# Long convolution and two mixture-of-experts layers: sums issued right behind the products, the filter's last layer in two passes, another warm-up, and 91 instead of 96 columns per place in the routing stage

**Profile.** How to read it: one execution, slowest core, us unless ns; L and a number is a source line. 1 busy time by engine, 2 the same in 40 slices (tenths; PEclk the granted TensorE clock), 3 DMA queues, 4 the chain that set the end, 5 groups by cost and what they waited for, 6 DMA issues and landing times. The chain is left out here.

```text
span 2050.2 us, 34634 instructions
## 1 busy us (share of the span) xinstructions
PE 1843.9 (90%) x9508; PEld 1547.3 (75%) x9508; DVE 1242.7 (61%) x3396; ACT 1001.2 (49%) x2185; POOL 583.7 (28%) x603
## 2 busy tenths in 40 slices
PE   8789988989989619999999999993999999999986
PEld 6665576559989517888888888893788888888886
DVE  1668776754767716777777777764555555555542
ACT  3563376432333305555555555551555555555543
POOL 0000000002777750333333333334033333333323
PEclk9899999987888759999999999996999999999998
DMA  4858694767999747777777777683666665665682
GB/s 142 218 140 254 202 235 141 214 186 216 323 301 319 241 155 272 239 250 255 250 253 252 247 252 254 242 326 119 245 232 207 225 234 207 225 234 207 229 308 110
DMA packets 193268, 469.51 MB, mean 229 GB/s; under 512 B 24691, under 2 KB 75455, under 8 KB 192792
## 3 DMA queue, kind: packets, MB, share of 16 engines
q1 hardware_dynamic: 163288, 412.13, 61.2%
q0 software_dynamic: 18688, 35.99, 4.9%
q10 hardware_dynamic: 11200, 20.26, 2.9%
HBM read 366.14 MB, written 105.28 MB: 230 GB/s over the span
## 5 line engine op out<-in xcount | busy, mean ns | idle before, releaser
L1306 DVE SCALAR_TENSOR_TENSOR m_hid<-m_pH,m_hid 128x512 fp32r<-128x512 f32 x784 | 540.9, 690 | 449.8 <-ACT m_hid L1241 443.9
L1241 ACT ACTIVATE m_hid<-m_pH 128x512 fp32r<-128x512 f32 x784 | 470.5, 600 | 534.4 <-PE m_pH L1164 534.4
L1162 PE MATMUL m_pH<-m_xT,m_w 128*128 128x512 f32 (+1 forms) x864 | 347.5, 402 | 7.8 <-DMA m_w<-halves 5.2
L1179 PE MATMUL m_pO<-m_hid,m_w 128*128 128x512 f32 (+1 forms) x864 | 323.0, 374 | 10.3 <-issue 10.3
L1381 POOL DMA_INDIRECT rows<-m_rows,m_idx x196 | 190.5, 972 | 476.9 <-ACT m_rows L1263 415.0
L1164 PE MATMUL m_pH<-m_xT,m_w 128*128 128x512 f32 (+1 forms) x864 | 323.3, 374 | 0.0
L1163 PE MATMUL m_pH<-m_xT,m_w 128*128 128x512 f32 (+1 forms) x864 | 322.5, 373 | 0.0
L1181 PE MATMUL m_pO<-m_hid,m_w 128*128 128x512 f32 (+1 forms) x864 | 321.5, 372 | 0.0
L1180 PE MATMUL m_pO<-m_hid,m_w 128*128 128x512 f32 (+1 forms) x864 | 320.3, 371 | 0.0
L1385 POOL DMA_INDIRECT out_dram<-m_rows,m_token x196 | 190.4, 972 | 429.8 <-ACT m_rows L1263 367.9
L1000 POOL DMA_INDIRECT rows<-oi_rows,oi_idx x192 | 196.4, 1023 | 102.0 <-issue 92.7
(11 more groups left out here) (192 smaller groups left out, 2303.1 us busy)
## 6 DMA issues: line engine op xcount, KB each, us to landing
m_w<-halves SPq DMA_DIRECT2D x216, 1024.0 KB, 7.2
conv_stage<-in_inner_dram SPq DMA_DIRECT2D x92, 256.0 KB, 3.1
inner_back<-conv_stage SPq DMA_DIRECT2D x92, 256.0 KB, 3.1
oi_C<-inner_back SPq DMA_DIRECT2D x32, 728.0 KB
m_x<-rows SPq DMA_DIRECT2D x88, 264.0 KB, 2.7
halves<-m_parts SPq DMA_DIRECT2D x33, 512.0 KB, 9.5
halves<-oi_parts ACTq DMA_DIRECT2D x32, 512.0 KB
conv_stage<-in_x_dram SPq DMA_DIRECT2D x32, 384.0 KB, 6.9
```

The source lines that it names most:

```text
L1162: nc.tensor.matmul(out, high, xT[:, s % 2, 0, cols], start=True, stop=False, skip_group_check=skip)
L1179: nc.tensor.matmul(out, high, hid[:, s % 2, c, 0, cols], start=(c == 0 and t == 0), stop=False, skip_group_check=skip)
L1241: nc.scalar.activation(hid[:, s % 2, c, 0, 0:TILE], pH[:, c % HB, 0:TILE], ACT.Relu).then_inc(H_high, 1)
L1306: nc.vector.scalar_tensor_tensor(hid[:, s % 2, c, 1, 0:TILE], pH[:, c % HB, 0:TILE], 0.0, hid[:, s % 2, c, 0, 0:TILE].bitcast(F32), ALU.ma ...
```

**Starting point.**

| | us |
|---|---|
| median of 3 runs (2048.15, 2060.18, 2061.36) | 2060.18 |
| the profiled execution's own time | 2052.0 |
| its span, first to last instruction | 2050.2 |
| first `output` matmul of the filter's network | 10.60 |
| first matmul of the outer transform | 47.95 |
| first matmul of the inner transform, half 0 and half 1 | 138.72, 333.00 |
| TensorE's wait before the first and the last but one `inverse` of half 0 | 0.86, 1.60 |
| last work of the convolution; first of the inverse stage | 448.43, 452.06 |
| first scatter; end of the last scatter of the inverse stage | 490.42, 751.60 |
| loads of C for groups 4, 5, 6 (each follows the `outer` of two groups before) | 505.99, 517.78, 529.78 |
| first instruction of m1 | 753.82 |

**Computes.**

```python
def reference(...):
    # 1. long convolution, B=2, S=11456, D=128
    h_filt = (np.maximum(pos_emb @ w1, 0.0) @ w2) * np.exp(-0.01 * pos)[:, None]
    u = x * v
    Uf, Hf = np.fft.rfft(u, n=2 * S, axis=1), np.fft.rfft(h_filt, n=2 * S, axis=0)
    y = np.fft.irfft(Uf * Hf[None], n=2 * S, axis=1)[:, :S]
    x = (x * y).reshape(B * S, D)                      # 22912 tokens
    # 2. mixture of 8 experts with a per-modality bias; 3. the same without a bias
    logits = x @ w_gate + modality_bias[modality_id]
    e_idx = np.argmax(logits, axis=1)
    gate_w = softmax(logits)[np.arange(N), e_idx]
    for e in range(8):
        mask = e_idx == e
        out[mask] = gate_w[mask, None] * (np.maximum(x[mask] @ w1[e], 0.0) @ w2[e])
```

**Modification.**

1. `output` runs in two passes over the 16 groups: first the upper 64 channels (half 1), then the lower 64, with 128 moving columns per matmul instead of 256, one PSUM bank per group and pass (four banks in turn). `weighed` has a buffer for every group. ScalarE does one copy of 512 columns for each of the 32 turns. The stores of the upper channels' rows go by SP's queue, once the first pass's 16 copies are done.
2. `LEAD[0]` is 3 instead of 2.
3. VectorE does `combine(t)` right after `multiply(t)`.
4. The warm-up of the inverse stage is five matmuls of 384 columns with 128 rows on `consts`, which lies in SBUF already, instead of six of 288 columns with 91 rows on `inv`, and the wait for `inv` comes behind it.
5. In the inverse stage a row has J = 91 places instead of 96. 4 x 91 x 2 = 728 positions a group are 5 or 6 chunks of 128: 91 chunks in all instead of 96, and 182 scatters instead of 192. x1T is one long row for all groups, so a chunk can reach over a group's border; y is written into it and multiplied in place, and VectorE's wait for `gate` to have read an older buffer is gone. The router's scratch `tl`, `tl2`, `tv` lies in xT's memory, which is free by then. The unused last two columns of a group of five chunks carry the number NOWHERE, and `logits` is zeroed once by GpSimd.

```diff
-WARM = 6
+WARM = 5
...
-    LEAD = (2, 3)
+    LEAD = (3, 3)
...
             sp.dma_start(W[:, :], outer_d).then_inc(W_in, 16)
+            sp.wait_ge(h_copied, GROUPS)
+            for i in range(4):
+                at = CHUNKS_H + 2 * i
+                sp.dma_start(h_d[:, 2 * i * CD * ST:2 * (i + 1) * CD * ST],
+                             stage[0:JP, at:at + 2].rearrange("p c w -> p (c w)")).then_inc(h_stored[i], 16)
             for u in range(CHUNKS_U):
                 load_signals(0, u)
...
-            def output(i):
+            def output(half, i):
+                turn = (1 - half) * GROUPS + i
                 pe.wait_ge(win_done, i + 1)
-                if i >= 2:
-                    pe.wait_ge(h_copied, 2 * (i - 1))
+                if turn >= 4:
+                    pe.wait_ge(h_copied, turn - 3)
                 for t in range(GRP):
-                    last = nc.tensor.matmul(pA[0:JP, 1, i % 2 * 2 + t // 2, t % 2 * 2 * D:(t % 2 + 1) * 2 * D],
-                                            weighed[:, i % 2, t * JP:(t + 1) * JP], w2s, start=True, stop=True)
+                    last = nc.tensor.matmul(pA[0:JP, 1, turn % 4, t * 2 * HD:(t + 1) * 2 * HD],
+                                            weighed[:, i, t * JP:(t + 1) * JP],
+                                            w2s.rearrange("p (e d) -> p e d", e=2)[:, :, half * HD:(half + 1) * HD],
+                                            start=True, stop=True)
                 last.then_inc(h_ready, 1)
...
                 if i >= 2:
-                    output(i - 2)
+                    output(1, i - 2)
+            for i in range(GROUPS):
+                output(0, i)
...
-            act.wait_ge(h_copied, 2 * GROUPS)
-            for i in range(4):
-                at = CHUNKS_H + 2 * i
-                act.dma_start(h_d[:, 2 * i * CD * ST:2 * (i + 1) * CD * ST],
-                              stage[0:JP, at:at + 2].rearrange("p c w -> p (c w)")).then_inc(h_stored[i], 16)
+            for turn in range(2 * GROUPS):
+                half, i = 1 - turn // GROUPS, turn % GROUPS
+                act.wait_ge(h_ready, turn + 1)
+                nc.scalar.activation(
+                    h[:, half * HD:(half + 1) * HD, :, i * GRP:(i + 1) * GRP].rearrange("p d e t -> p e d t"),
+                    pA[0:JP, 1, turn % 4].rearrange("p (t e d) -> p e d t", t=GRP, e=2), ACT.Copy
+                    ).then_inc(h_copied, 1)
...
-                if i >= 2:
-                    dve.wait_ge(h_ready, i - 1)
-                nc.vector.scalar_tensor_tensor(weighed[:, i % 2], pA[:, 0, i % 2, 0:GC], 0.0, win[:, i],
+                nc.vector.scalar_tensor_tensor(weighed[:, i], pA[:, 0, i % 2, 0:GC], 0.0, win[:, i],
...
-                for t in range(T + 1):
-                    if t < T:
-                        multiply(half, t)
-                    if t >= 1:
-                        combine(half, t - 1)
+                for t in range(T):
+                    multiply(half, t)
+                    combine(half, t)
...
+GJ = GRP * J
+FIRST = [2 * GJ * i // 128 for i in range(GROUPS + 1)]
...
-                            last = nc.tensor.matmul(pY[:, half, eo, t * JP:(t + 1) * JP],
+                            last = nc.tensor.matmul(pY[:, half, eo, t * J:(t + 1) * J],
                                                     C[:, i % 2, half, eo, t, part * 128:(part + 1) * 128],
-                                                    inv[:, ((0, 1), (2, 0))[eo][part], :],
+                                                    inv[:, ((0, 1), (2, 0))[eo][part], 0:J],
...
-                for cc in range(CC):
-                    k = i * CC + cc
+                for k in range(FIRST[i], FIRST[i + 1]):
                     if k >= 2:
                         pe.wait_ge(G_read, 2 * (k - 1))
                     for half in range(2):
-                        last = nc.tensor.matmul(pG[:, cc % 2, half * 128:half * 128 + NG],
-                                                x1T[:, i % 2, half, cc * 128:(cc + 1) * 128], gates[:, half, :],
+                        last = nc.tensor.matmul(pG[:, k % 2, half * 128:half * 128 + NG],
+                                                x1T[:, half, k * 128:(k + 1) * 128], gates[:, half, :],
...
-                nc.tensor.matmul(pG[0:JP, 0, 0:3 * JP], inv[:, 0, :], inv[:, :, :].rearrange("k m j -> k (m j)"),
-                                 start=True, stop=True, skip_group_check=True)
+                nc.tensor.matmul(pG[:, 0, 0:3 * 128], consts[:, 0:128], consts[:, :], start=True, stop=True,
+                                 skip_group_check=True)
+            pe.wait_ge(inv_in, 16)
...
-                if i >= 1:
-                    dve.wait_ge(x1_done, 2 * (i - 1) + half + 1)
+                both = x1T[:, half, i * 2 * GJ:(i + 1) * 2 * GJ]
                 for m, op in enumerate((ALU.subtract, ALU.add)):
-                    nc.vector.tensor_tensor(y[:, half, m], pY[:, half, 0, 0:GC], odd[:, half], op).then_inc(y_done, 1)
+                    nc.vector.tensor_tensor(both[:, m * GJ:(m + 1) * GJ], pY[:, half, 0, 0:GJ], odd[:, half], op
+                                            ).then_inc(y_done, 1)
...
-                if i >= 2:
-                    dve.wait_ge(G_ready, CC * (i - 1))
-                nc.vector.tensor_tensor(x1T[:, i % 2, half], y[:, half].rearrange("p m c -> p (m c)"),
-                                        xT[:, i % 2, half].rearrange("p m c -> p (m c)"), ALU.mult
-                                        ).then_inc(x1_done, 1)
+                nc.vector.tensor_tensor(both, both, xT[:, i % 2, half], ALU.mult).then_inc(x1_done, 1)
...
             pool.memset(rows[:, :, :, TOKEN + 1:ROW], 0.0).then_inc(cleared, 1)
+            pool.memset(logits[:, :, :, :], 0.0).then_inc(cleared, 1)
...
-                for t in range(n):
+                for t in range(B * chunks(i)):
                     if ahead < GROUPS and t == n // 4:
                         pool.wait_ge(Y_ready, 2 * ahead + 1)
                     if ahead < GROUPS and t == 2 * n // 4:
-                        pool.wait_ge(G_ready, CC * (ahead - 1) + CC // 2)
+                        pool.wait_ge(G_ready, FIRST[ahead - 1] + chunks(ahead - 1) // 2)
                     if ahead < GROUPS and t == 3 * n // 4:
                         pool.wait_ge(Y_ready, 2 * ahead + 2)
```

More of the change, by code:

```diff
@@ L527, in __init__ @@
         self.ends_i = sb("ends_i", [128, E], I32)
[L528 to L529 removed]
+        if room is None:
+            room = sb("room", [128, 3 * E * ENTRIES])[:, :]
+        self.tl, self.tl2 = (room[:, i * E * ENTRIES:(i + 1) * E * ENTRIES].rearrange("p (t e) -> p t e", e=E)
+                             for i in range(2))
+        self.tv = room[:, 2 * E * ENTRIES:3 * E * ENTRIES].rearrange("p (i t) -> p i t", t=ENTRIES)
         self.wg = sb("wg", [D, E])
@@ L714 @@
 NG = 2 * HD + B * E
+GJ = GRP * J
+FIRST = [2 * GJ * i // 128 for i in range(GROUPS + 1)]
+assert FIRST[-1] * 128 == 2 * HS * J and all(b - a in (COLS // B - 1, COLS // B) for a, b in zip(FIRST, FIRST[1:]))
 def inverse_stage(nc, xT_d, c_d, mr_d, w_gate, route_d, consts, gates, numbers, mod_i, bias_s, rows_d, table,
                   weights, halves_d):
-    n, P = COLS, 128
-    CC = n // B
+    n = COLS
+    chunks = lambda i: FIRST[i + 1] - FIRST[i]
     with ExitStack() as ctx:
@@ L935, in copy_back @@
                     act.wait_ge(L_read, i - 1)
-                for cc in range(CC):
-                    act.wait_ge(G_ready, i * CC + cc + 1)
+                if i == 0:
+                    act.wait_ge(cleared, 2)
+                for k in range(FIRST[i], FIRST[i + 1]):
+                    cc = k - FIRST[i]
+                    act.wait_ge(G_ready, k + 1)
                     for half in range(2):
@@ L1004, in settle @@
             def settle(i):
-                pool.wait_ge(scattered[i % 4], 16 * n * (i // 4 + 1))
+                pool.wait_ge(scattered[i % 4], 16 * B * sum(chunks(m) for m in range(i % 4, i + 1, 4)))
                 pool.sem_inc(rows_free, 1)
@@ L1466, in tiles, with by_group_of_tokens, by_chunk_of_tokens @@
                      np.concatenate([np.full(BIG, ENTRIES), q])])
-def by_chunk_of_tokens(t):
-    t = by_group(t).reshape(B, GROUPS, COLS // B, 128)
-    return t.transpose(3, 1, 2, 0).reshape(128, GROUPS, COLS)
+def by_group_of_tokens(t):
+    t = t[..., :J]
+    return t.reshape(t.shape[:-2] + (GROUPS, GRP, J)).swapaxes(-4, -3)
+def by_chunk_of_tokens(t, missing):
+    t = by_group_of_tokens(t).reshape(B, FIRST[-1], 128)
+    out = np.full((128, GROUPS, COLS // B, B), missing, dtype=t.dtype)
+    for i in range(GROUPS):
+        out[:, i, :FIRST[i + 1] - FIRST[i]] = t[:, FIRST[i]:FIRST[i + 1]].transpose(2, 1, 0)
+    return out.reshape(128, GROUPS, COLS)
 def laid_out(inputs):
```

48 lines of the change are left out of this document (19 added, 29 removed).

**Predicted.** TensorE waits for signals early and limps in the inner transform; GpSimd's scatters set the inverse stage's end. 2052.0 - 14.8 - 28.5 - 10.6 - 9.9 = 1988.2, forecast as 1990 us; 8-in-10 range 1976 to 2012.

**Outcome.** New time over old: 0.9687, so faster.

The changed kernel takes 1992.26 us, the median of four runs (1989.81 to 1993.94), against 2058.3 us before: a ratio of 0.9687, with a 95% interval of 0.9651 to 0.9723. The forecast was 1990. The profiled execution took 1989.81 us with a span of 1988.0 (before 2052.0 and 2050.2), so the spans differ by 62.2 us. A second set of six runs of the same kernel has a median of 1993.33, a ratio of 0.9707 (0.9675 to 0.9739) and a profiled span of 1993.3.

A forecast was written before the change was run, and what follows sets the result against it.

The forecast's parts named there:

- The filter: Filter's network in two passes: 0.117 us a narrow record, outer transform starting at 50.2 instead of 47.95, 2.3 later.
- The first signals and LEAD 3: Outer transform before the first `forward`: earlier stores and longer lead bring that `forward` to 123.9 from 138.72, gain 14.8.
- Sums behind their products: Inner transform: VectorE's new order cuts the step to 2.15 us, gain 28.5, bounds 0 to 31.
- 4 at the ends: Ends of the inner transform's halves: waits of 0.86 and 1.60 before single `inverse` removed, taken as 4 us.
- the six buffers cover the bursts: Inner transform, half 0: DMA share rises to 0.96, close to full, but six buffers cover bursts.
- Scatters: Inverse stage after group 0: 172 scatters instead of 180 at 1.323 us each, gain 10.6.
- Start of the stage: Inverse stage: full clock before `outer` and five `gate` chunks bring the first scatter 9.9 us earlier; 2.3 if clock stays low.
- Low clock in `outer`: Inverse stage: the clock does not rise in the warm-up or falls again in `outer`, 1998 us; chance 25%.
- Narrow matmul: Filter: 128-column records cost 0.14, 6 us less gain; in a rival shared with slower scatters, 2000 to 2007; chance 18%.
- DMA or VectorE holding the step at 2.44: Inner transform: the new order of sums gives 0, 2018 us; chance 7%.
- VectorE slower than TensorE: Inner transform: waiting for products makes VectorE the bound; kernel slower from a wait of 0.94 us on; chance 2%.
- Fewer scatters no gain: Inverse stage: TensorE and not GpSimd sets the end, 2001 us; chance 3%.

The follow-up runs named there:

- before_new_order: Kernel before the change, with only VectorE's sums moved right behind their products in the inner transform: 2029.61 us, ratio 0.9867.
- both warm-up experiments: Changed kernel with the old warm-up back (91 rows, after the wait for `inv`): 2005.94 us; with the new warm-up on 91 rows: 1997.59 us.
- gate_first_filler: Changed kernel with `gate` of group 1 ahead of `outer` of group 2 and four unread matmuls before the first `gate`: 1994.43 us, ratio 0.9715.
- dve_pad: Changed kernel with one more VectorE memset behind every pair of sums in the inner transform: 1996.12 us, one run.
- old_warm: Changed kernel with the old warm-up back (six matmuls on the 91 rows of `inv`, after it has landed): 2005.94 us, ratio 0.9753.

**Why the prediction was right, point by point.**

- **The filter.** T, the start of the outer transform, came at 47.54, where 50.2 was forecast: the narrow record costs 0.109 and not 0.117, 2.0 over 256 records. The first `output` came 0.3 earlier, and the rest is handshakes; in other profiles with the same filter code T lies between 47.68 and 50.68. The value was taken from the nearest row, which has 128-column weights and 96 moving columns; half of the old record (0.108) was the better guide. The Trainium skill, page "TensorE: Matmul & The Clock Gate", section "LDWEIGHTS (loading the stationary operand)", was on that side: by its time for a load of 96 columns, the load hides behind 128 moving ones. By that rule, the trace agrees.
- **The first signals and LEAD 3.** From T to the first `forward` 73.7 were laid out and 75.6 measured; with the earlier T the gain is 15.6 instead of 14.8. The round of four chunks is 11.64, as in half 1 before. The missing 1.9 lie at the start: a chunk at reduced clock (6.90 for 32 records instead of 5.25); the profiles without it have 74.1. That VectorE and not data would bound the start holds: the two waits of 1.34 and 1.65 end with VectorE's copies. The forecast's first sum has a slip that nothing rests on: 0.64 and 1.89 - 0.2 make 2.33, and the groups' pitch in the trace is 2.37.
- **Sums behind their products.** 28.5 forecast, 25.7 measured in the two halves, 25.8 alone on the kernel before. The step is the 2.15 forecast; the term that was mis-sized is the "4 at the ends". Before, the starts of `inverse` from the first wait to the one of 1.60 (145.41 to 252.90 in half 0, 338.31 to 445.80 in half 1) make 22 pairs of 4.886 each, where the forecast counted 21 (its 24.5 is 24.4 by its own factors). So the 1.60 lies inside a pair as long as any other: it was no extra cost. The 44 pairs at 4.886 - 2 x 2.153 = 0.58 give 25.5, the late load takes 1.16 back, and some 1.4 is left for the ends; half 1 still ends with a wait, 0.86 before the last `inverse`. That the six buffers cover the bursts was therefore nearly right, not quite.
- **Scatters.** 10.6 forecast. In the first profile the stretch is 12.6 shorter, in the second 9.1; the count of eight fewer and the 1.31 to 1.33 each hold, there is no pause over 0.40 us among the 172 of either profile, and the difference is the chance of the pace.
- **Start of the stage.** 9.9 forecast, 9.8 measured (65.6 to 55.9). The number is better than its parts. The first scatter comes 8.6 earlier after the end of half 1 (42.6 before, 34.0 now), not 9.9: the first of `C` had landed 6.8 us after the stage's start, where 5.9 was laid out. The other 1.2 come behind it, with two scatters fewer in front of group 1, which the forecast didn't count. And 65.6 is itself one of two values: before_new_order, with the old inverse stage untouched, has 61.1, since the clock stayed at 1.00 in the first 32 records of group 2's `outer`, where it fell in the profile of the kernel before. Timeline of TensorE, before and then before_new_order:

```profile
490.69 6.28 PE L793 MATMUL oi_pY<-oi_inv,oi_C 91*128 91x96 f32 x32 [0.83 <-DVE oi_y L847]
...
470.83 3.78 PE L791 MATMUL oi_pY<-oi_inv,oi_C 91*128 91x96 f32 x32 [0.83 <-DVE oi_y L845]
```

In the changed kernel it falls there as well (5.73 for these records), so 9.8 compares like with like, and against 61.1 the gain would be 5.2. Of the 9.8, 8 are the clock, by both warm-up experiments, and 2.9 come with the columns (the sixth chunk of `gate`, which was put at 1.0, and the two scatters less in group 0); they overlap by about 1.
- **The sum.** By stretches: the first outer matmul 0.4 earlier, then 15.2, 13.1, 2.1, 12.7, 9.8, 12.6 and -3.6: 62.3, the difference of the spans within rounding. 63.8 was the forecast. The 2.1 of *between* and the -3.6 of *rest* belong to no part: other profiles of the same code move by more. That the sum fits so well is in part luck: part 3 gave 2.8 less than forecast, and the pace of the scatters in the first profile made up 2.0 of it. In the second profile the span is 56.9 shorter than before. The medians of 1992.26 and 1993.33 lie 2 to 3 above the forecast.
- **The rivals.** Low clock in `outer`: it was seen in one of ten profiles, so 25% was high, but it exists. Narrow matmul: no. DMA or VectorE holding the step at 2.44: no, at a share of 0.94 and with 0.13 to spare; a transfer held a single step. VectorE slower than TensorE: no, the wait for the products is the 0.12 laid out. Fewer scatters no gain: no; GpSimd sets the end.

**What to carry to other kernels.**

A limp of two steps is read from the starts of one instruction, not from busy shares: TensorE counted as 46.6 of 50 us busy, and its step still became 12% shorter by one reordering on another engine. When several parts of a change touch one cover (stores, loads, how far ahead an engine works), undoing one tells what it holds together with the others, not its share. An end of a stretch is priced by the same starts: a longer wait there (1.60) need not be a longer step. And an experiment of this kernel is judged in the stretch that it edits: 5 us of chance elsewhere are as large as most of the prices looked for.

**What the runs showed of the hardware that was not expected.**

- Two warm-ups of ten records that differ only in their rows end at different clocks: on 128 rows 0.82 to 1.00 before `outer`, on 91 rows 0.50 until `gate`. Once the clock is up, `outer` on 91 rows keeps it (64 records in 7.40). The Trainium skill has in "TensorE: Matmul & The Clock Gate", section "The HAM clock gate", that sustained activity opens the gate; the 128-row warm-up agrees, the 21 us of almost unbroken work on 91 rows don't.
- A clock that was raised can be taken back soon: in nine of the ten profiles with the 128-row warm-up it falls to 0.50 within 4 us of the end of the first `outer`, around TensorE's wait of 2.62 to 2.72 (0.54 from 427 to 430 in the changed kernel), and rises again during or just behind `gate`. So the new warm-up buys these 64 records at full clock and little behind them. In the tenth it falls earlier: 0.50 right at the start of `outer` in one execution of gate_first_filler, after a wait of 1.91, while dve_pad kept it after one of 2.06. Whether the wait, the work on 91 rows before it or chance decides was not found.
- The stretch with the outer transform between the halves takes from 73.5 to 80.1 us with the same instructions. Busy time of the changed kernel there, from the first profile (73.5), columns as in the earlier trace rows:

```profile
250.00:270.00 20.00, 18.44 (x112) 17.40 (x112) 15.10 (x19) 15.95 (x23) 0.00 (x0) 1.00 1.04 277
```

and of old_warm (80.1):

```profile
250.00:270.00 20.00, 14.14 (x72) 13.64 (x73) 11.46 (x14) 11.56 (x17) 0.00 (x0) 0.83 1.03 233
```

The DMA engines are full in both by their share, and moved 277 GB/s in the one and 233 in the other. TensorE waits longer for the rows of the filter and then runs at a lower clock, in the first profile of the changed kernel and then in old_warm:

```profile
250.23 7.75 PE L319 MATMUL conv_pA<-conv_W,conv_stage 96*128 96x184 f32 x48 [2.04 <-DMA conv_stage<-filter_rows]
...
255.11 10.11 PE L319 MATMUL conv_pA<-conv_W,conv_stage 96*128 96x184 f32 x48 [5.48 <-DMA conv_stage<-filter_rows]
```

3.4 of the 6.6 us between the two profiles are this wait, and 2.4 are the clock. Why the same transfers run at different rates wasn't tried.
